# Linear attention and two dense layers on one core: other tile widths, smaller weight pieces, and a first tile begun unit by unit

## The chip, the cores and the metric

The kernel runs on one core of a Trainium2 chip. The metric is the device time of one execution in microseconds, the median over several runs. The engines are TensorE (PE in the profile, with PEld for its weight loads), VectorE (DVE), ScalarE (ACT), GpSimd (POOL) and SyncE (SP), which issues most of the DMAs.

## What is computed

The inputs are q, k and v of shape (4, 8, 576, 64), and two pairs of weights, w_in (512 x 2048) and w_out (2048 x 512). All are f32.

```
q_s = softmax of q over its 64 features       k_s = softmax of k over its 576 positions
kv  = k_s^T v  (64 x 64 for each head)        a   = q_s kv
x   = a as 2304 tokens x 512                  (4 batches x 576 positions, 8 heads x 64)
y   = softplus(x @ w_in) @ w_out              layer 1
out = elu(y @ w_in2) @ w_out2                 layer 2, f32, 2304 x 512
```

## The kernel before

**Precision.** A product of f32 values is made of three matmuls in the type f32r: high part by high part, high by low, low by high. Weights and activations are therefore split: ScalarE copies the value into an f32r tile (`w_high` L339, `split_high_part` L377), and another engine subtracts this from the value (`w_low` L298 on POOL, `split_low_part` L577 and `split_g` L595 on VectorE).

**Attention.** The work is cut into 16 units, one for each batch and pair of heads (128 features). A unit goes through all engines. VectorE finds the maxima of k and q (`k_maximum` L519, `q_maximum`), TensorE transposes the column maximum and broadcasts it (`k_max_transpose` L698, `k_max_broadcast` L702 by way of `k_maximum_whole` L526 and max_diag), VectorE and POOL subtract, ScalarE takes exponentials, and POOL multiplies q by the reciprocal sums (`q_multiply` L294). TensorE then transposes q (`q_transpose` L707), forms kv (`kv_product` L715) and, after `kv_normalise` L558, the product x of 576 columns in two halves (`x_product` L731). ScalarE copies x to its place in the tile xy with a permutation of the columns (`xT_copy` L365). The four units of batch 0 come first, alone. Those of batches 1 to 3 are spread over the first three tiles of layer 1, one in four steps (`UNIT_AT` L48).

**The layers.** Each layer has six tiles of T = 384 tokens, and a tile has 16 steps, one for each block f of 128 hidden features. In a step TensorE makes `hidden` (L737: 12 matmuls of 384 columns into one of two h banks) and then, for the block two steps earlier, `down` (L756, layer 1: 12 matmuls of 384 columns into four y banks) or `down_out` (L776, layer 2: 9 matmuls of 512 columns, with 128 tokens as the weight operand). Between them ScalarE runs three passes for softplus (L393) or two for elu (L405), and VectorE makes g_hi, g and g_lo (L602 to L622). `hidden` of a step waits until g of two steps before is done, and `down` waits for g_hi and then, for its last four matmuls, for g_lo.

**Weights.** Each layer's weights come in 16 pieces of 512 KB, through three buffers, from SP's queue (`load_piece` L221). A piece is cast by ScalarE and its low part made by POOL, and only then is its buffer free. In the first tile of layer 1 POOL makes one piece a step behind the unit's q operation (`units` L306). The second layer's pieces follow in the last tile of layer 1, into the same weight tiles. SP's queue is a list written out by hand (L236 on), in which loads of k, q, v and pieces alternate, and some wait until a unit has released its buffer. Tiles 1 to 4 of layer 1 and the later tiles of layer 2 are loops, and the other tiles are written out.

**Output.** ScalarE and VectorE copy the three y banks of a tile of layer 2 to a stage, and SP stores each 128 x 512 block with one DMA.

Of the kernel before, what the change touches and what calls it, by code (L numbers as in the profile page):

```python
# [15 lines left out]
def build(nc, q, k, v, w_in, w_out, w_in2, w_out2, out):  # L34
# [7 lines left out]
    HALF = S // 2  # L42
    T = 384
    TILES = B * S // T
    MB = T // P
    WC = 2 * P
    WP = 2 * (DF // WC)
    UNIT_AT = (0, 4, 8, 12)  # L48
    assert D == 64 and DM == PAIRS * P and S == J * SP and TILES == 6 and len(UNIT_AT) == PAIRS


    q_dram = q.rearrange("b (g h) (p j) d -> b g h p j d", h=2, j=J)
    k_dram = k.rearrange("b (g h) (p j) d -> b g p h (j d)", h=2, j=J)
    v_dram = v.rearrange("b (g h) (p j) d -> b g h p j d", h=2, j=J)

    with ExitStack() as ctx:
# [3 lines left out]
        def bank(name):  # L60
            return ctx.enter_context(nc.psum_tensor(name, [P, 512], F32))
# [3 lines left out]


        w1_hi = sb("w1_hi", [P, KB, DF], F32R)
        w1_lo = sb("w1_lo", [P, KB, DF], F32R)
        w2_hi = sb("w2_hi", [P, FB, DM], F32R)
        w2_lo = sb("w2_lo", [P, FB, DM], F32R)  # L70

        xy = sb("xy", [P, KB, B * S])

        x_hi = sb("x_hi", [P, KB, T], F32R)
        x_lo = sb("x_lo", [P, KB, T], F32R)

        hidden_act = sb("hidden_act", [P, 3 * T])
        fold = hidden_act[:, 0:2 * T].rearrange("p (i t) -> p i t", i=2)
        g = hidden_act[:, 2 * T:3 * T]
        g_hi = sb("g_hi", [P, 2, T], F32R)  # L80
        g_lo = sb("g_lo", [P, 2, T], F32R)

        W = J * 2 * D
        V1 = D + 1
        ubuf = sb("ubuf", [P, 4 * W + 2 * J * V1])
        kb = [ubuf[0:SP, i * W:(i + 1) * W].rearrange("p (h j d) -> p h j d", h=2, j=J) for i in (0, 1)]
        qb = [ubuf[0:SP, i * W:(i + 1) * W].rearrange("p (j h d) -> p j h d", h=2, j=J) for i in (2, 3)]
        vb = ubuf[0:SP, 4 * W:4 * W + 2 * J * V1].rearrange("p (h j d) -> p h j d", h=2, j=J)


        for u in (2, 3):
            kb.append(xy[0:SP, 2 * u - 4, S:S + W].rearrange("p (h j d) -> p h j d", h=2, j=J))
            qb.append(xy[0:SP, 2 * u - 3, S:S + W].rearrange("p (j h d) -> p j h d", h=2, j=J))
# [816 lines left out]
```

## Time and profile before

| what | us |
|---|---|
| median of three runs (lowest 887.75, highest 888.91) | 887.79 |
| the profiled execution's own time | 888.83 |
| its span, from the first to the last instruction | 887.0 |
| PE busy | 861.9 |
| DVE busy | 483.8 |
| ACT busy | 362.4 |
| POOL busy | 124.5 |

The span and the busy times belong to one profiled execution, whose own time lies 1.0 us above the median. An engine's busy time is the time in which at least one of its instructions runs. Matmuls overlap, so the duration of one (338 ns on the average for 384 columns) is longer than the distance from one start to the next, and paces are read from starts. In the stretches a column gives each engine's busy us and its count of instructions, then the granted TensorE clock as a share of 2.4 GHz, the DMA share and GB/s. "u" and "y" are PSUM banks of units and of the down pass, "h" those of the hidden pass.

### The profile page before, as it was taken

To read this page: it belongs to the slowest core of one execution; us is meant where nothing else is said; L and a number is where in the kernel's file an instruction comes from. 1 tells how busy PE (TensorE), PEld (TensorE's weight loads), DVE (VectorE), ACT (ScalarE), POOL (GpSimd) and SP (SyncE) were. 2 spreads that over 40 slices of the span, in tenths; PEclk is the share of its full clock that TensorE was granted. 3 is DMA by queue.
4 is the path that set the end of the run, shared out by engine and by line. 5 is a ranking of instruction groups with operands and counts; after the bars stand their busy time and mean duration, and the time that the engine had idled before them with its cause. 6 is when DMAs were issued, how large, how long until landed. Compare 5 with 4: busy or idle time off the path is not lost.

```text
span 887.0 us, 13337 instructions
## 1 busy us (share of the span) xinstructions
PE 861.9 (97%) x4912; PEld 808.3 (91%) x4912; DVE 483.8 (55%) x834; ACT 362.4 (41%) x681; POOL 124.5 (14%) x74
## 2 busy tenths in 40 slices
PE   4799999999999999999999999999999999999998
PEld 3688899999999999999999999999999999998997
DVE  7799976567555434434777534434434434434333
ACT  3765564555555334334565323223223223223222
POOL 4555411111110000000454300000000000000000
PEclk9699999999999999999999999999999999999999
DMA  9634411122102000000232001000000000000000
GB/s 208 169 101 135 116 41 41 43 64 55 40 13 72 1 1 1 0 0 0 72 121 93 24 1 37 1 1 33 3 0 26 9 0 24 12 0 24 12 0 35
DMA packets 60739, 36.12 MB, mean 41 GB/s; under 512 B 38944, under 2 KB 58400, under 8 KB 60704
## 3 DMA queue, kind: packets, MB, share of 16 engines
q1 hardware_dynamic: 59520, 35.36, 14.6%
q10 hardware_dynamic: 1184, 0.30, 0.2%
q8 instruction: 21, 0.34, 0.2%
q14 instruction: 14, 0.11, 0.0%
HBM read 30.93 MB, written 4.72 MB: 40 GB/s over the span
## 4 chain that ended last, share of the span: by engine, by line
PE 90%; issue 4%; DVE 4%; ACT 1%; DMA 1%; ACTq 0%; DVEq 0%
PE h L747 29%; PE y L782 15%; PE h L752 14%; PE y L766 14%; PE y L786 7%; PE y L770 7%; PE u L734 1%; PE u L727 1%; DVE k_max L523 1%; DMA ubuf<-in_q_dram 1%; PE u L711 1%; DVE g_hi L606 1%; DVE hidden_act L609 0%; DVE q_stat L543 0%; DVE ubuf L556 0%
## 5 line engine op out<-in xcount | busy, mean ns | idle before, releaser
L747 PE MATMUL h<-x_hi,w_hi 128*128 128x384 f32 x768 | 259.4, 338 | 0.7 <-DVE hidden_act L609 0.7
L747 PE MATMUL h<-x_hi,w_lo 128*128 128x384 f32 x768 | 259.1, 337 | 0.0
L617 DVE SCALAR_TENSOR_TENSOR g_hi<-hidden_act,h 128x384 fp32r<-128x384 f32 x96 | 53.2, 554 | 220.6 <-PE y L786 199.9
L599 DVE TENSOR_TENSOR g_lo<-hidden_act,g_hi 128x384 fp32r<-128x384 f32 x192 | 161.1, 839 | 20.0
L752 PE MATMUL h<-x_lo,w_hi 128*128 128x384 f32 x768 | 164.2, 334 | 0.0
L409 ACT ACTIVATE hidden_act<-h 128x384 f32<-128x384 f32 x96 | 47.2, 492 | 280.4 <-PE h L752 280.3
L747 PEld LDWEIGHTS h<-x_hi,w_hi 128*128 128x128 f32 x768 | 144.7, 188 | 5.0 <-POOL w_lo L304 0.9
L747 PEld LDWEIGHTS h<-x_hi,w_lo 128*128 128x128 f32 x768 | 144.6, 188 | 3.9
L752 PEld LDWEIGHTS h<-x_lo,w_hi 128*128 128x128 f32 x768 | 136.0, 188 | 0.5
L766 PE MATMUL y<-g_hi,w_hi 128*128 128x384 f32 x384 | 134.7, 351 | 0.0
L766 PE MATMUL y<-g_hi,w_lo 128*128 128x384 f32 x384 | 128.8, 335 | 0.0
L606 DVE SCALAR_TENSOR_TENSOR g_hi<-h,hidden_act 128x384 fp32r<-128x384 f32 x96 | 53.4, 556 | 128.9 <-PE y L770 102.6
L782 PE MATMUL y<-w_lo,g_hi 128*128 128x512 f32 x288 | 113.3, 393 | 0.0
L782 PE MATMUL y<-w_hi,g_hi 128*128 128x512 f32 x288 | 113.2, 393 | 0.0
L398 ACT ACTIVATE hidden_act<-h 128x384 f32<-128x384 f32 x96 | 47.7, 497 | 140.0 <-PE h L752 140.0
L786 PE MATMUL y<-w_hi,g_lo 128*128 128x512 f32 x288 | 83.8, 392 | 0.0
L770 PE MATMUL y<-g_lo,w_hi 128*128 128x384 f32 x384 | 82.1, 334 | 0.0
L766 PEld LDWEIGHTS y<-g_hi,w_hi 128*128 128x128 f32 x384 | 72.1, 188 | 1.8
L766 PEld LDWEIGHTS y<-g_hi,w_lo 128*128 128x128 f32 x384 | 72.2, 188 | 0.6
L770 PEld LDWEIGHTS y<-g_lo,w_hi 128*128 128x128 f32 x384 | 68.0, 188 | 0.0
L786 PEld LDWEIGHTS y<-w_hi,g_lo 128*128 128x128 f32 x288 | 54.1, 188 | 12.4
L304 POOL TENSOR_TENSOR w_lo<-ubuf,w_hi 128x1024 fp32r<-128x1024 f32 x16 | 38.6, 2418 | 186.9 <-ACT w_hi L349 186.9
(92 smaller groups left out, 828.0 us busy)
## 6 DMA issues: line engine op xcount, KB each, us to landing
out_dram<-ubuf SPq DMA_DIRECT2D x18, 256.0 KB, 2.0
xy<-in_moe_w_in_dram SPq DMA_DIRECT2D x8, 512.0 KB, 4.1
xy<-in_moe_w_out_dram SPq DMA_DIRECT2D x8, 512.0 KB, 3.6
ubuf<-in_moe_w_in_dram SPq DMA_DIRECT2D x8, 512.0 KB, 3.3
ubuf<-in_moe_w_out_dram SPq DMA_DIRECT2D x8, 512.0 KB, 3.5
ubuf<-in_k_dram SPq DMA_DIRECT2D x14, 288.0 KB, 3.9
ubuf<-in_v_dram SPq DMA_DIRECT2D x28, 144.0 KB, 3.7
ubuf<-in_q_dram SPq DMA_DIRECT2D x26, 144.0 KB, 3.4
```

The costliest lines, as they stand in the source:

```text
L304: nc.gpsimd.tensor_tensor(lo, src, hi.bitcast(F32), ALU.subtract).then_inc(wlo_done, 1)
L398: nc.scalar.activation(a, h_bank[f % 2][:, 0:T], ACT.Abs).then_inc(folded, 1)
L409: nc.scalar.activation(a, h_bank[f % 2][:, 0:T], ACT.Relu, scale=-1.0).then_inc(folded, 1)
L599: nc.vector.tensor_tensor(g_lo[:, f % 2, :], g, g_hi[:, f % 2, :].bitcast(F32), ALU.subtract).then_inc(glo_done, 1)
L606: nc.vector.scalar_tensor_tensor(out=g_hi[:, f % 2, :], in0=h_bank[f % 2][:, 0:T], scalar=0.0, in1=fold[:, f % 2, :], op0=ALU.max, op1=ALU ...
L617: nc.vector.scalar_tensor_tensor(out=g_hi[:, f % 2, :], in0=fold[:, f % 2, :], scalar=-1.0, in1=h_bank[f % 2][:, 0:T], op0=ALU.add, op1=AL ...
L747: nc.tensor.matmul(h_bank[f % 2][:, 0:T], w[:, kk, cols], x_hi[:, kk, :], start=(kk == 0 and w is w1_hi), stop=False)
L752: last = nc.tensor.matmul(h_bank[f % 2][:, 0:T], w1_hi[:, kk, cols], x_lo[:, kk, :], start=False, stop=(kk == KB - 1))
L766: nc.tensor.matmul(y_bank[nb][:, 0:T], w[:, f, nb * P:(nb + 1) * P], g_hi[:, f % 2, :], start=(f == 0 and w is w2_hi), stop=False)
L770: last = nc.tensor.matmul(y_bank[nb][:, 0:T], w2_hi[:, f, nb * P:(nb + 1) * P], g_lo[:, f % 2, :], start=False, stop=(f == FB - 1))
L782: nc.tensor.matmul(y_bank[m][:], g_hi[:, f % 2, m * P:(m + 1) * P], w[:, f, :], start=(f == 0 and w is w2_hi), stop=False)
L786: return nc.tensor.matmul(y_bank[m][:], g_lo[:, f % 2, m * P:(m + 1) * P], w2_hi[:, f, :], start=False, stop=(f == FB - 1))
```

## The change

The kernel is rewritten with the same arithmetic for each value. These are the differences:

- Each layer has five tiles: 480, 512, 512, 400 and 400 tokens in layer 1, and 512, 512, 512, 384 and 384 in layer 2. All tiles are written out, without loops. In layer 2 a tile has three or four y banks.
- The weights of a layer come in 32 pieces of 256 KB, through four buffers in layer 1 and five in layer 2. In the first tile two pieces a step are cast and split, and POOL makes them ahead of the unit's q operation.
- The first four f blocks of the first tile are summed while batch 0 is worked (`hidden_part`). Once unit u has given its 128 rows of x, the 12 matmuls of four blocks that need these rows run, into the two h banks and the two unit banks. For these x_hi and x_lo come straight from PSUM (`x_first`, `x_first_low`). In the rest of the first tile a unit takes three steps.
- g_lo is made by POOL (`g_low`) instead of VectorE, behind the step's pieces and q operation, and g takes the place of the activation.
- Tokens are kept in the permuted order, so x is copied without a permutation (480 and 96 columns), and the store puts rows in place with one DMA for each run of at most 96 tokens.
- Units 0 to 3 have their own buffers for k and q, and units 0 to 2 for v, most of them in the room of weight tiles that are filled later.

```diff
-    T = 384
-    WC = 2 * P
-    UNIT_AT = (0, 4, 8, 12)
...
+    SIZES = [(480, 512, 512, 400, 400), (512, 512, 512, 384, 384)]
+    UNIT_AT = [(3, 6, 9, 12), (0, 4, 8, 12), (0, 4, 8, 12)]
...
+    ORDER = [
+        [("i", 0, 0), ("i", 0, 1), ("i", 0, 2), ("i", 0, 3), ("o", 0), ("o", 1),
+         ("i", 1, 0), ("i", 1, 1), ("i", 1, 2), ("i", 1, 3), ("o", 2), ("o", 3),
+         ("i", 2, 0), ("i", 2, 1), ("o", 4), ("i", 2, 2), ("o", 5), ("i", 2, 3), ("o", 6), ("o", 7),
+         ("i", 3, 0), ("i", 3, 1), ("o", 8), ("i", 3, 2), ("o", 9), ("i", 3, 3), ("o", 10), ("o", 11),
+         ("o", 12), ("o", 13), ("o", 14), ("o", 15)],
...
+    FIRST_SLOTS = {f: [2 * f + 4, 2 * f + 5] for f in range(14)}
...
+        raw = [[xy[:, 2 + i // 2, FREE + i % 2 * C:FREE + (i % 2 + 1) * C] for i in range(4)],
+               [ubuf[:, i * C:(i + 1) * C] for i in range(5)]]
...
+        def hidden_bank(n):
+            return u_bank[n - 2] if n in (2, 3) else h_bank[n % 2]
...
+            for what in ("k0", "v0", "k1", "q1", 0, "v1", "k2", "q2", 1, "v2", "k3", "q3", 2, "v3", 3,
+                         4, 5, 6, 7, 8, 9, "k4", "q4", 10, 11, 12, 13, "v4", 14, 15, "k5", "q5", 16, 17, 18, 19,
+                         "v5", "k6", "q6", 20, 21, 22, 23, 24, 25, "v6", "k7", "q7", 26, 27, 28, 29, 30, 31, "v7"):
...
+                    for b, j, p, n, c in runs(g, m):
+                        sp.dma_start(out_dram[b, j, p:p + n, :], ostage[c:c + n, m, :]).then_inc(out_done[m], 16)
...
+            def g_low(n, t):
+                pool.wait_ge(ghi_done, n + 1)
+                pool.wait_ge(g_done, n + 1)
+                nc.gpsimd.tensor_tensor(g_lo[:, n % 2, 0:t], fold[:, n % 2, 0:t], g_hi[:, n % 2, 0:t].bitcast(F32),
+                                        ALU.subtract).then_inc(glo_done, 1)
+            q_subtract(0)
             for u in range(PAIRS):
                 if u < PAIRS - 1:
+                    q_subtract(u + 1)
+                q_multiply(u)
+                w_low(0, u)
+            for g in range(2 * TILES):
+                for f in range(FB):
+                    if g == 0:
+                        for i in FIRST_SLOTS.get(f, ()):
+                            w_low(0, i)
+                    if g == TILES - 1:
+                        for what in LATER[f]:
+                            w_low(1, PLACE[1][what])
+                    if g == TILES:
+                        for what in LATER.get(FB + f, ()):
+                            w_low(1, PLACE[1][what])
+                    for u, at in units(g):
+                        if f == at:
+                            q_subtract(u)
+                        if f == at + 2:
+                            q_multiply(u)
+                    g_low(g * FB + f, size(g))
...
+            def x_first(u):
+                act.wait_ge(x_done, 2 * u + 1)
+                nc.scalar.copy(x_hi[:, u, 0:MAIN], x_product_at(u, 0)).then_inc(xhi_done, 1)
+                act.wait_ge(x_done, 2 * u + 2)
+                nc.scalar.copy(xy[:, u, MAIN:S], x_product_at(u, 1)).then_inc(xT_done, 1)
...
+            def softplus(n, t):
+                a = fold[:, n % 2, 0:t]
+                after_all(act, glo_done, n - 1)
+                nc.scalar.activation(a, hidden_bank(n)[:, 0:t], ACT.Abs).then_inc(folded, 1)
                 act.wait_ge(folded, n + 1)
...
+                    if g == 0 and f == 0:
+                        w_high(0, FIRST_SLOTS[0][0])
+                    if f == FB - 1 and g < 2 * TILES - 1:
+                        act.wait_ge(h_ready, n + 1)
+                        if g + 1 >= TILES:
+                            evacuated(act, g + 1)
+                        elif units(g):
+                            act.wait_ge(xT_done, copied(units(g)[-2][0], 1))
+                        if g == 0:
+                            act.wait_ge(xT_done, PAIRS)
+                        for kk in range(KB - 1 if units(g) else KB):
+                            split_high(g + 1, kk)
+                    (softplus if g < TILES else elu)(n, t)
+                    if f == 0 and g > 0:
+                        (y_copy if g <= TILES else out_copy)(g - 1)
+                    if g == 0:
+                        for i in FIRST_SLOTS.get(f, ()):
+                            if i > FIRST_SLOTS[0][0]:
+                                w_high(0, i)
+                    if g == TILES - 1:
+                        for what in LATER[f]:
+                            w_high(1, PLACE[1][what])
...
+            def x_first_low(u):
+                dve.wait_ge(xhi_done, u + 1)
+                nc.vector.tensor_tensor(x_lo[:, u, 0:MAIN], x_product_at(u, 0), x_hi[:, u, 0:MAIN].bitcast(F32),
                                         ALU.subtract).then_inc(xlo_done, 1)
...
-            def split_g(n, f):
-                dve.wait_ge(ghi_done, n + 1)
-                dve.wait_ge(g_done, n + 1)
-                nc.vector.tensor_tensor(g_lo[:, f % 2, :], g, g_hi[:, f % 2, :].bitcast(F32),
-                                        ALU.subtract).then_inc(glo_done, 1)
...
+            def softplus(n, t):
+                a, h = fold[:, n % 2, 0:t], hidden_bank(n)[:, 0:t]
                 dve.wait_ge(activated, n + 1)
                 after_all(dve, g_used, n - 1)
+                nc.vector.scalar_tensor_tensor(out=g_hi[:, n % 2, 0:t], in0=h, scalar=0.0, in1=a,
+                                               op0=ALU.max, op1=ALU.add).then_inc(ghi_done, 1)
+                dve.wait_ge(ghi_done, n + 1)
+                nc.vector.scalar_tensor_tensor(out=a, in0=h, scalar=0.0, in1=a,
+                                               op0=ALU.max, op1=ALU.add).then_inc(g_done, 1)
...
+            def hidden_part(kk):
+                pe.wait_ge(wlo_done, kk + 1)
+                for pair in ((0, 1), (2, 3)):
+                    pe.wait_ge(xhi_done, kk + 1)
+                    for f in pair:
+                        for w in (w_in_hi, w_in_lo):
+                            nc.tensor.matmul(hidden_bank(f)[:, 0:MAIN], w(0, kk)[:, f_cols(f)], x_hi[:, kk, 0:MAIN],
+                                             start=(kk == 0 and w is w_in_hi), stop=False)
+                    pe.wait_ge(xlo_done, kk + 1)
+                    for f in pair:
+                        last = nc.tensor.matmul(hidden_bank(f)[:, 0:MAIN], w_in_hi(0, kk)[:, f_cols(f)], x_lo[:, kk, 0:MAIN],
+                                                start=False, stop=(kk == KB - 1))
+                        if kk == KB - 1:
+                            last.then_inc(h_ready, 1)
...
+            k_max_transpose(0)
+            k_max_broadcast(0)
+            for u in range(PAIRS + 1):
+                if u:
+                    q_transpose(u - 1, 0)
+                    q_transpose(u - 1, 1)
+                if u < PAIRS - 1:
+                    k_max_transpose(u + 1)
+                if u < PAIRS:
+                    kv_product(u)
+                if u < PAIRS - 1:
+                    k_max_broadcast(u + 1)
+                if u:
+                    x_product(u - 1)
+                if u >= 2:
+                    hidden_part(u - 2)
+            hidden_part(PAIRS - 1)
+            down(0, 0)
+            down(0, 1)
+            for g in range(2 * TILES):
+                for f in range(4 if g == 0 else 0, FB + 1):
                     if f < FB:
+                        hidden(g, f)
+                    if f == 0:
+                        (down if g <= TILES else down_out)(g - 1, FB - 1)
+                    for u, at in units(g):
+                        if f == at + 4:
+                            x_product(u)
+                    for u, at in units(g):
+                        if f == at + 2:
+                            k_max_broadcast(u)
+                        if f == at + 3:
+                            q_transpose(u, 0)
+                            kv_product(u)
+                    if f >= 2:
+                        (down if g < TILES else down_out)(g, f - 2)
+                    for u, at in units(g):
                         if f == at + 1:
+                            if u == PAIRS:
+                                pe.wait_ge(g_done, 4)
+                            k_max_transpose(u)
                         if f == at + 3:
+                            q_transpose(u, 1)
+            down_out(2 * TILES - 1, FB - 1)
```

## Rows read from the trace of the kernel before

**Rows 1.** The page's first part: busy us (share of the span) xinstructions.
```profile
PE 861.9 (97%) x4912; PEld 808.3 (91%) x4912; DVE 483.8 (55%) x834; ACT 362.4 (41%) x681; POOL 124.5 (14%) x74
```

**Rows 2.** Stretches: busy PE, PEld, DVE, ACT, POOL; granted clock, DMA, GB/s.
```profile
0.00:37.00 37.00, 20.65 (x147) 15.35 (x148) 28.50 (x51) 17.78 (x30) 17.94 (x21) 0.85 0.99 207
37.00:125.00 88.00, 82.81 (x539) 77.67 (x539) 79.99 (x103) 53.91 (x93) 44.33 (x22) 0.99 0.38 107
416.00:485.00 69.00, 69.00 (x400) 68.95 (x399) 51.00 (x58) 40.75 (x71) 28.73 (x12) 1.00 0.29 92
...
30.00:39.20 9.20, 8.32 (x43) 6.68 (x44) 4.34 (x9) 7.21 (x15) 6.14 (x3) 0.50 0.42 100
```

**Rows 3.** Timeline of PE in layer 1: start us, us, instruction; 24 matmuls lie between.
```profile
302.91 0.33 PE L747 MATMUL h<-x_hi,w_hi 128*128 128x384 f32 x1
...
307.07 0.33 PE L747 MATMUL h<-x_hi,w_hi 128*128 128x384 f32 x1
```

**Rows 4.** Timeline of PE in layer 2, one step.
```profile
701.34 0.39 PE L782 MATMUL y<-w_hi,g_hi 128*128 128x512 f32 x1
...
702.72 0.85 PE L786 MATMUL y<-w_hi,g_lo 128*128 128x512 f32 x3
703.42 0.33 PE L747 MATMUL h<-x_hi,w_hi 128*128 128x384 f32 x1
...
705.52 0.39 PE L782 MATMUL y<-w_hi,g_hi 128*128 128x512 f32 x1
```

**Rows 5.** The chain of waits at the end: start us, us, what.
```profile
877.22 1.39 PE y L782 x6
...
879.30 1.36 PE y L782 x6
```

**Rows 6.** Timeline, first 46 us: k subtractions, first dense matmuls, third hidden block.
```profile
15.31 0.95 DVE L556 TENSOR_TENSOR ubuf<-ubuf,h 96x768 f32<-96x768 f32 x1
...
21.37 0.95 DVE L556 TENSOR_TENSOR xy<-xy,y 96x768 f32<-96x768 f32 x1
...
37.24 0.94 PE L747 MATMUL h<-x_hi,w_hi 128*128 128x384 f32 x1
...
38.30 0.52 PE L747 MATMUL h<-x_hi,w_hi 128*128 128x384 f32 x1
38.62 0.52 PE L747 MATMUL h<-x_hi,w_lo 128*128 128x384 f32 x1
...
44.98 0.33 PE L752 MATMUL h<-x_lo,w_hi 128*128 128x384 f32 x1
```

**Rows 7.** Waits of PE from 0 to 125 us: us in total, times, longest.
```profile
PE u L705 <- DVE max_diag L533: 4.5, 3, 1.5
```

**Rows 8.** Timeline of DVE and POOL in the first tile.
```profile
62.83 5.63 DVE L599 TENSOR_TENSOR g_lo<-hidden_act,g_hi 128x384 fp32r<-128x384 f32 x1
...
63.31 4.74 POOL L304 TENSOR_TENSOR w_lo<-xy,w_hi 128x1024 fp32r<-128x1024 f32 x2
...
68.38 0.24 DVE L530 TENSOR_REDUCE k_stat<-u 128x1 f32<-128x96 f32 x1
...
69.98 0.56 DVE L599 TENSOR_TENSOR g_lo<-hidden_act,g_hi 128x384 fp32r<-128x384 f32 x1
```

**Rows 9.** Line L705 on PE: first in tile 0; in tile 1 (two a unit).
```profile
47.31 0.35 PE L705 MATMUL u<-max_diag,ones 128*96 128x128 f32 x1 [1.47 <-DVE max_diag L533]
...
L705 PE MATMUL u<-max_diag,ones x8: 271/272/272, 130.7 to 189.8; 128*96 128x128 f32 x8
```

**Rows 10.** Groups of instructions by line: mean ns of one behind the busy us.
```profile
L606 DVE SCALAR_TENSOR_TENSOR g_hi<-h,hidden_act 128x384 fp32r<-128x384 f32 x96 | 53.4, 556 | 128.9 <-PE y L770 102.6 <-ACT hidden_act L402 26.2
L402 ACT ACTIVATE hidden_act<-hidden_act 128x384 f32<-128x384 f32 x96 | 50.5, 526 | 3.0
...
L304 POOL TENSOR_TENSOR w_lo<-xy,w_hi 128x1024 fp32r<-128x1024 f32 x16 | 38.0, 2389 | 3.6 <-ACT w_hi L349 3.6
...
L292 POOL TENSOR_TENSOR ubuf<-ubuf,q_stat 96x768 f32<-96x768 f32 x14 | 20.6, 1472 | 100.6 <-DVE q_stat L538 100.6
```

More of the change, by code:

```diff
@@ L75, in build @@
[L75 to L93, printed above, removed]
-        vb0 = [vb, hidden_act[0:SP, 0:2 * J * V1].rearrange("p (h j d) -> p h j d", h=2, j=J)]
+        def shared(scratch, name, shape):
+            with nc.sbuf_tensor(scratch, [P, 4 * C], F32) as early:
+                pass
+            return early, sb(name, shape, F32R)
@@ L95, in build @@
+        g_lo = sb("g_lo", [P, 2, C], F32R)
+        ubuf = sb("ubuf", [P, 5 * C])
         k_max = sb("k_max", [SP, 2 * D])
@@ new lines, in copied, with runs, stored @@
+        def copied(u, part):
+            return u + 1 if u < PAIRS else PAIRS + 2 * (u - PAIRS) + part + 1
+        def runs(g, m):
+            made, c, end = [], start_of(g) + m * P, start_of(g) + (m + 1) * P
+            while c < end:
+                b, j, p = c // S, c % S // SP, c % SP
+                n = min(SP - p, end - c)
+                made.append((b, j, p, n, c - start_of(g) - m * P))
+                c += n
+            return made
+        def stored(g, m):
+            return 16 * sum(len(runs(i, m)) for i in range(TILES, g) if m < blocks(i))
@@ L704, in k_max_broadcast, with q_transpose @@
+            def k_max_broadcast(u):
                 pe.wait_ge(diag_done, u + 1)
[L705 to L707 removed]
+                nc.tensor.matmul(maxima(u)[0:SP], ones[:], max_diag[:], start=True, stop=True).then_inc(bc_done, 1)
+            def q_transpose(u, part):
                 pe.wait_ge(qmul_done, u + 1)
[L709 to L712 removed]
+                if u < PAIRS and part == 0:
+                    after_all(pe, xhi_done, u)
+                    after_all(pe, xlo_done, u)
+                elif u < PAIRS:
+                    after_all(pe, xT_done, u)
+                elif part:
+                    pe.wait_ge(qT_done, 2 * u + 1)
+                elif u > PAIRS:
+                    pe.wait_ge(xT_done, copied(u - 1, 1))
+                first, end = (0, J - 1) if part == 0 else (J - 1, J)
+                for j in range(first, end):
+                    last = nc.tensor.transpose(q_turned(u, part)[:, (j - first) * SP:(j - first + 1) * SP],
+                                               qb[kq_at(u)][:, j].rearrange("p h d -> p (h d)"), ident[0:SP, 0:SP])
```

855 lines of the change are left out of this document (368 added, 487 removed).

## The prediction

> **What bounds the kernel now.** I read the page's busy shares first, then the stretches, then the waits of TensorE, then single matmuls. TensorE is busy 861.9 of 887.0 us [rows 1], and the stretches say where the other 25.1 lie [rows 2]: 16.4 in the first 37 us, while the four attention units of batch 0 are worked, and 5.2 between 37 and 125, the first tile. The rest is the end, where the last rows go out; between, TensorE has no gap. So only three things can move the time: what a column costs TensorE in the dense streams, when the dense stream starts, and the waits in the first tile. VectorE is 55% busy, the other engines less; they matter only where TensorE waits for them.
>
> What a column costs: in the middle of layer 1 a step of 24 matmuls of 384 columns takes 307.07 - 302.91 = 4.16 us, 173.3 ns each [rows 3]. In layer 2 six matmuls of 512 columns take 1.38 us and the 12 hidden matmuls of 384 beside them 2.10 us, 175 ns each [rows 4]. In the chain of waits the six take 1.39 us, 231.7 ns each, while hidden blocks alternate with them, and 1.36 us, 226.7 ns, behind the last hidden block [rows 5]. 173.3 x 512 / 384 is 231: by the former figure a column costs the same at either width, by the latter 2% less at 512.
>
> The first tile: dense work starts at 37.24 us at half the pace (0.32 us a matmul, the granted clock 0.50 of full speed from 30 to 39.2, the 1.2 GHz level [rows 2, 6]). TensorE then waits 4.5 us in three places for VectorE's max_diag [rows 7]. The reason: VectorE's g_lo, 0.56 us when it is alone, took 5.63 us while POOL made two w_lo pieces, and the unit's column maximum stood behind it [rows 8]. From the first broadcast of a unit in tile 0 (47.3) to the first in tile 1 (130.7) 83.4 us pass [rows 9]; between the later ones it is (189.8 - 130.7)/3 = 19.7 us a unit, so 78.8 for four. The excess is 4.6 us, and with the wait of 1.5 ahead of the first broadcast 6.1.
>
> **The change, part by part.** Reference point: span 887.0, profiled time 888.83, median of the three runs 887.79. I sum in span and subtract from the median; the profiled run lies 1.0 us above it.
>
> *Width of the tiles.* The columns that TensorE multiplies stay: 2304 tokens x 384 matmuls in layer 1, 2304 x 192 plus 864 matmuls of 512 in layer 2 (18 token blocks before and after). Only the number of matmuls falls, from 4320 to 3744. Layer 1 before: 2304 x 0.1733 = 399.3 us. After, 768 matmuls of 512, 384 of 480, 768 of 400: with 231.7 ns for 512 and a straight line to 173.3 at 384 (217.2, 180.8) this is 177.9 + 83.4 + 138.9 = 400.2; with 226.7 (213.4, 180.0) 174.1 + 81.9 + 138.2 = 394.2. The new form has no row. I take the middle, 229.2 ns, since 231.7 was seen in layer 2, where the 384 form itself pays 175 instead of 173.3: 397.2, a gain of 2.1 us (ends -0.9 and 5.1). Layer 2's hidden blocks: before 1152 x 0.175 = 201.6; after 576 x 0.2292 + 384 x 0.175 = 199.2, a gain of 2.4 (ends 0.9 and 3.8). Together **4.5 us**, ends 0 and 8.9.
> The Trainium skill, "TensorE: Matmul & The Clock Gate", section "Wait — 56ns, not 53.3ns?", gives the gap between matmuls at full clock as N/2.4 plus about 2.5 ns whatever N is; 384 columns would then take 162.5 ns and 512 215.8. The trace does not agree (173.3 and 227 to 232). By that rule the 576 matmuls fewer would give back 1.4 us where I put 4.5.
>
> *The start.* The unit chain runs on VectorE: about 6.1 us a unit, from one k subtraction to the next [rows 6]. New in it is x_first_low, about 0.7 us a unit (a 384-column VectorE pass is 0.56 [rows 10]). Unit 2's subtraction, at 21.37 before, now follows x_first_low(0), which needs the x product: about 22.4. Then, step by step: k_exp to 24.2; kv product 24.3 to 25.2; whole maximum to 26; x product of unit 1 to 28; hidden_part(0) 12 x 0.215 = 2.6 to 30.6; unit 3's k_exp to 30.7, its kv product and x product 2 to 33.4; hidden_part(1) to 36; q transposes, qT copies and x product 3 to 38.3; hidden_part(2) to 40.9, hidden_part(3) to 43.5. That is at full clock. The clock was at 0.50 from 30 to 39.2 although TensorE was busy 8.3 of 9.2 us there [rows 2], so some parts will run at 0.40 us a matmul; I add 3.5 us. The first f block is then ready (T0) after 41 of the 48 matmuls, 1.5 us before the end: T0 = 45.5, ends 42 (no slow part) and 51 (all slow). By T0 41 x 0.215 = 8.8 us of dense work are done. Before, the third hidden block ended near then [rows 6]: 36 matmuls, 6.2 us. **Gain 2.6 us**; ends 4.8 (at 42, against 23 matmuls, 4.0) and -1.6 (at 51, against 60, 10.4).
>
> *Waits of the first tile.* g_lo on POOL removes VectorE's blocked pass, and with it the 6.1 us of excess. In its place: POOL's queue has in each f step two w_lo pieces (half of 2.39, so 1.2 us each), a q operation in two steps of three (1.47), and g_lo last (512/1024 of 2.39, so 1.2) [rows 10]. From T0: three ScalarE passes and VectorE's g_hi take 2.6 us while 1.3 of matmuls are left, so down(0,0) waits 1.1; its low half waits 0.5 for POOL; down(0,1) waits 1.0 for the next g_lo, which stands behind two pieces; hidden(4) needs ten pieces, and the tenth is cast on ScalarE behind three softplus (8.4 us) and split on POOL at 10.8: another 1.5. That is 4 us. Later, in each unit, q_multiply stands behind the step's second piece: softplus 1.9, two casts 1.1, splits to 4.9, q_multiply to 6.4 after h_ready, and the q transpose is due at 5.6: 0.8 x 4 = 3.2. k_max_transpose waits for x_copy behind softplus and casts: 0.5 in all. Sum 7.7 against 6.1: **loss 1.6 us**; ends +4 (2 us of waits) and -6 (12). A step of 24 matmuls is 5.2 us and a unit adds 3.0 in three steps, so 18.6 us stand against POOL's own 7.2 + 3.6 + 2.9 = 13.7.
>
> *Hidden edits.* Pieces of 256 KB in four slots: a slot is free two steps, over 10 us, ahead of its next use. SP's waits for v5, k6 and q6 stand ahead of piece 20, which is cast two steps later; piece 26 behind q7 has one step: zero, unless a wait grows by 6 us. The wider softplus (some 1.9 us ScalarE from 0.53 a pass of 384, 1.4 VectorE, in a step of 5.5 [rows 10]) and g_lo (1.2 POOL) lie inside the two steps that the down pass is behind: zero, and if that cover goes, 0.5 to 1 us a step. The repeated tiles are written out and not looped: zero, since the last tile of layer 1 was written out before and has no gap [rows 2]. Contiguous x copies shorten ScalarE, which nobody waits for. At the end g_lo takes 0.9 instead of 0.56, and each token block goes out in two DMAs: **loss 0.5**, ends 0 and 1.
>
> Sum: 4.5 + 2.6 - 1.6 - 0.5 = 5.0 us: span 882.0, median 887.79 - 5.0 = **882.8 us**.
>
> **The rivals.**
> *A, POOL's queue becomes the bound of tile 0 (slower).* Everything that TensorE needs there passes one queue in order. If a step must wait for its own pieces, it lasts ScalarE's 3.0 us and then 2.4 + 1.2 + 1.5: 8.1 us, 6.6 in the step without a q operation, 22.8 a unit against 18.6. Four units lose 16.8, of which 3.7 are in my sum: 13 us more, 895.8. It decides once g_lo is over 4 us later than I place it (12 us is its due time after h_ready, 8 my estimate). For it: each piece chains ScalarE, POOL and the next DMA. Against: POOL has 4.9 us to spare in a unit.
> *B, a matmul carries a fixed cost and the clock rises early (faster).* 226.7 ns at 512 everywhere, 4.4 us more, and T0 = 42, 2.2 more: 876.2. For it: the end of the kernel [rows 5]. Against: the middle of layer 2 [rows 4].
> *C, the start gives nothing: the clock stays at its lower level through the parts.* T0 = 51: 4.2 us less, 887.0. For it: the granted clock of 0.50 in a stretch 90% busy [rows 2]. In this case the change does not do what its words say: the sums made unit by unit displace no idle time.
>
> **How the numbers follow.** My forecast 0.5, A 0.19, B 0.17, C 0.14. Runs of this kernel differ by 0.13%, so 0.2% (1.8 us: 886.0 and 889.6) is about what can be told from no change. Forecast: 0.46 faster, 0.03 same, 0.01 slower, its own range 878 to 887. A: 0.01 same, 0.18 slower. B: faster. C: 0.03 faster, 0.08 same, 0.03 slower. Sum 0.66 / 0.12 / 0.22. The unknown ends add up to 865 at best and 896 at worst; the range 873 to 890 leaves out about 0.17 of A's weight and a little below B.
>
> **What would show it.** Right: a first f block ready near 45 us; hidden matmuls of 512 columns 227 to 232 ns apart; no VectorE pass stretched to 4 us in tile 0; TensorE waits of 6 to 9 us between 45 and 125, put down to POOL's g_lo, w_lo or q operation; no wait after tile 0. Wrong: waits inside tiles 1 to 9, 512-column matmuls outside 226 to 233 ns, or hidden_part(3) ending before 41 or after 52 us.

## The result and the profile after

The changed kernel takes 879.27 us, the median of 4 runs (878.71 to 880.73), against 888.13 for the kernel before in 4 runs: ratio 0.9902, 95% interval 0.9885 to 0.9919, 8.9 us less. The profiled execution took 879.65 us, with a span of 877.9 us against 887.0. The forecast was 882.8 us with a range of 873 to 890: the direction and the range held, and the gain came out almost twice the forecast's 5.0. The time lies about half way between the forecast and rival B's 876.2.

The page's line of busy shares of the changed kernel:

```profile
PE 850.6 (97%) x4336; PEld 731.0 (83%) x4336; DVE 341.2 (39%) x570; ACT 337.9 (38%) x617; POOL 317.0 (36%) x267
```

Beside [rows 1], VectorE is busy 143 us less and POOL 193 us more, and TensorE is busy 11.3 us less for the same columns. That last number is the first sign of where the gain lies: it is no idle time won back, TensorE does its work in less time. Part of it is the clock of the start, as the next rows show.

The stretches of the changed kernel (us from and to, length, busy us and instructions of PE, PEld, DVE, ACT and POOL, granted clock, DMA share, GB/s):

```profile
0.00:37.00 37.00, 23.26 (x162) 17.31 (x163) 25.18 (x51) 14.05 (x25) 17.89 (x23) 1.00 0.70 146
37.00:125.00 88.00, 80.01 (x434) 64.98 (x433) 46.72 (x73) 51.67 (x96) 62.36 (x51) 1.00 0.47 122
30.00:39.20 9.20, 8.54 (x64) 6.79 (x64) 3.59 (x10) 3.47 (x8) 4.05 (x3) 1.00 0.18 51
```

Against [rows 2], TensorE's idle time in the first 37 us falls from 16.4 to 13.7 us, and that between 37 and 125 rises from 5.2 to 8.0: in sum it stays. The granted clock of the first 37 us is 1.00, where it was 0.85, and from 30 to 39.2 us 1.00 for 0.50. What TensorE waits for in the changed kernel, from 44 to 137 us, the first tile (total us, times, longest):

```profile
PE u L676 <- POOL ubuf L335: 2.0, 2, 1.1
PE h L727 <- POOL w_lo L341: 1.3, 1, 1.3
PE y L747 <- DVE g_hi L588: 1.2, 1, 1.2
PE u L676 <- POOL xy L335: 1.1, 1, 1.1
PE y L751 <- POOL g_lo L346: 1.1, 2, 0.8
PE u L661 <- DVE max_diag L520: 0.7, 1, 0.7
```

These are 7.3 us (the rounded lines give 7.4), and after them TensorE waits once more in the whole run (0.5 us, at the end). The 4.5 us for max_diag of [rows 7] have become 0.7; q transposes that stand behind POOL's q_multiply (L335) are new.

The dense paces, from the chain of the changed kernel that ended last: a 400-token tile of layer 1 (340 us), a 512-token tile of layer 2 (600) and a 384-token tile of layer 2 (820); start, us, line, count:

```profile
345.29 1.44 PE y L747 x8
...
602.26 1.81 PE h L727 x8
...
604.98 1.81 PE y L764 x8
...
821.96 1.41 PE h L727 x8
...
824.07 1.39 PE y L764 x6
```

At 400 columns eight matmuls take 1.44 us, 180.0 ns each. At 512 columns a hidden block's twelve take 2.72 us (602.26 to 604.98), 226.7 ns each, and eight take 1.81 us there and in the down pass behind it. Where a hidden block of 384 alternates with a down pass of 512, the old figures stand: 231.7 for 512 and 1.41 us for eight of 384, 176 each [rows 4, 5].

**Where the 9.1 us of span come from.** I cut both spans at the first hidden matmul of a tile. Where the cuts differ in tokens, I price the difference at the 173.3 ns of [rows 3]: 96 tokens of layer 1 are a quarter of a tile's 384 matmuls, 16.64 us.

| part | before | after | gain | gain, last down step with its tile |
|---|---|---|---|---|
| start and tile 0 (480 tokens) | 122.20 + 16.64 = 138.84 | 136.54 | 2.3 | 1.8 |
| rest of layer 1 (1824 tokens) | 357.52 - 16.64 = 340.88 | 338.19 | 2.7 | 3.1 |
| layer 2, first 1536 tokens | 267.60 | 260.65 | 6.95 | 6.4 |
| last 768 tokens and the end | 139.68 | 142.52 | -2.84 | -2.2 |

The matmuls at the cuts, of the kernel before and of the changed one (the spans end at 887.0 and 877.9):

```profile
122.20 0.33 PE L747 MATMUL h<-x_hi,w_hi 128*128 128x384 f32 x1
...
479.72 0.33 PE L747 MATMUL h<-x_hi,w_hi 128*128 128x384 f32 x1
...
747.32 0.33 PE L747 MATMUL h<-x_hi,w_hi 128*128 128x384 f32 x1
```

```profile
136.54 0.40 PE L727 MATMUL h<-x_hi,w_hi 128*128 128x512 f32 x1
...
474.73 0.39 PE L727 MATMUL h<-x_hi,w_hi 128*128 128x512 f32 x1
...
735.38 0.33 PE L727 MATMUL h<-x_hi,w_hi 128*128 128x384 f32 x1
```

At a cut the last down step of the tile before it is still to come, and these steps differ in length: 2.08 us before at every cut, and 2.60, 2.16 and 2.72 after (12 matmuls of 480, 400 and 512 columns). The last column puts each step with its own tile; it is the one to compare with the prediction.

### The profile page after: what moved, and what is told of

The parts are those of the page before. It is cut to its first block, busy times and chain, and to the rows that moved or that the text cites. A ratio compares the mean times of both kernels' runs of the same rounds, so it can differ in the third digit from the quotient of the medians.

```text
span 877.9 us, 11139 instructions
## 1 busy us (share of the span) xinstructions
PE 850.6 (97%) x4336; PEld 731.0 (83%) x4336; DVE 341.2 (39%) x570; ACT 337.9 (38%) x617; POOL 317.0 (36%) x267
## 4 chain that ended last, share of the span: by engine, by line
PE 92%; POOL 2%; DVE 2%; issue 1%; ACT 1%; DMA 1%; SPq 0%; POOLq 0%; DVEq 0%
PE h L727 29%; PE y L764 15%; PE y L747 14%; PE h L732 14%; PE y L768 7%; PE y L751 7%; PE u L695 1%; PE u L687 1%; POOL w_lo L341 1%; PE u L676 1%; PE y L695 1%; DMA early<-in_k_dram 1%; PE h L708 0%; POOL g_lo L346 0%; POOL ubuf L335 0%
## 5 line engine op out<-in xcount | busy, mean ns | idle before, releaser
L346 POOL TENSOR_TENSOR g_lo<-fold,g_hi 128x512 fp32r<-128x512 f32 (+3 forms) x160 | 188.8, 1180 | 478.4 <-DVE fold L601 288.8
L727 PE MATMUL h<-x_hi,w_hi 128*128 128x512 f32 (+3 forms) x464 | 172.0, 371 | 1.3 <-POOL w_lo L341 1.3
L727 PE MATMUL h<-x_hi,w_lo 128*128 128x512 f32 (+3 forms) x464 | 171.0, 369 | 0.0
L732 PE MATMUL h<-x_lo,w_hi 128*128 128x512 f32 (+3 forms) x464 | 114.1, 367 | 0.0
L727 PEld LDWEIGHTS h<-x_hi,w_hi 128*128 128x128 f32 x464 | 87.2, 188 | 13.7 <-POOL w_lo L341 1.7
L747 PE MATMUL y<-g_hi,w_hi 128*128 128x512 f32 (+2 forms) x240 | 91.0, 379 | 1.2 <-DVE g_hi L588 1.2
L747 PE MATMUL y<-g_hi,w_lo 128*128 128x512 f32 (+2 forms) x240 | 88.5, 369 | 0.0
L751 PE MATMUL y<-g_lo,w_hi 128*128 128x512 f32 (+2 forms) x240 | 59.6, 370 | 1.1 <-POOL g_lo L346 1.1
L727 PE MATMUL h<-x_hi,w_hi_last 128*128 128x512 f32 (+3 forms) x160 | 59.4, 371 | 0.0
L727 PE MATMUL h<-x_hi,w_lo_last 128*128 128x512 f32 (+3 forms) x160 | 59.0, 369 | 0.0
```

The lines of the kernel that those rows point to most:

```text
L346: nc.gpsimd.tensor_tensor(g_lo[:, n % 2, 0:t], fold[:, n % 2, 0:t], g_hi[:, n % 2, 0:t].bitcast(F32), ALU.subtract).then_inc(glo_done, 1)
L727: nc.tensor.matmul(hidden_bank(n)[:, 0:t], w(f // 4, kk)[:, f_cols(f)], x_hi[:, kk, 0:t], start=(kk == 0 and w is w_in_hi), stop=False)
L732: last = nc.tensor.matmul(hidden_bank(n)[:, 0:t], w_in_hi(f // 4, kk)[:, f_cols(f)], x_lo[:, kk, 0:t], start=False, stop=(kk == KB - 1))
L747: nc.tensor.matmul(y_bank[nb][:, 0:t], w(f)[:, nb * P:(nb + 1) * P], g_hi[:, n % 2, 0:t], start=(f == 0 and w is w_out_hi), stop=False)
L751: last = nc.tensor.matmul(y_bank[nb][:, 0:t], w_out_hi(f)[:, nb * P:(nb + 1) * P], g_lo[:, n % 2, 0:t], start=False, stop=(f == FB - 1))
```

## The experiments

Nine kernels ran, one of them twice. The sixth and the seventh start from the kernel before, the others from the changed one. Each ratio is to the kernel before on the same chip, whose medians there lay between 888.49 and 888.73.

**1. The unit-by-unit sums, moved behind the last unit.**

```diff
-                if u >= 2:
-                    hidden_part(u - 2)
-            hidden_part(PAIRS - 1)
+            for kk in range(KB):
+                hidden_part(kk)
```

> The changed kernel, with the four hidden_part calls moved behind the last unit, so that the sums of the first four f blocks no longer stand between the units. My theory: parts 0 to 2 fill time in which TensorE would wait; moved, the last unit ends about 1 us earlier (near 38.5 us), and the 48 matmuls end near 38.5 + 10.4 = 49, or 51 to 53 where the first run at the lower clock, against 44.8: 4 to 8 us slower than the changed kernel, 883 to 887. Rival (the start is the whole gain of 8.9 us): 9 us slower or more. Rival (the start gives nothing): within 1 us.

886.01 us (885.27 to 886.77), ratio 0.9970 [0.9958, 0.9983], with a span of 885.0, 7.1 us longer than the changed kernel's. The last x product and some of the 48 matmuls on its TensorE timeline, the first and the last among them:

```profile
38.10 2.31 PE L695 MATMUL y<-qT,kv 128*128 128x480 f32 x4 [0.58 <-ACT qT L397]
40.12 0.75 PE L708 MATMUL h<-x_hi,w_hi 128*128 128x480 f32 x1
...
41.87 1.00 PE L712 MATMUL h<-x_lo,w_hi 128*128 128x480 f32 x2
42.67 0.51 PE L708 MATMUL u<-x_hi,w_hi 128*128 128x480 f32 x1
...
51.48 0.59 PE L712 MATMUL u<-x_lo,w_hi 128*128 128x480 f32 x2
```

They end 7.1 us later than in the changed kernel (44.37 there, below), and the whole run is later by as much. The sums do fill idle time, so rival C (the start gives nothing) is out. The expectation's number held, and one step of it did not: the last unit was to end 1 us earlier, at 38.5, and ends at 40.12, where the changed kernel has it at 39.50 in spite of the sums in between. Its x product takes 2.31 us here and 1.24 in the changed kernel (the line at 38.48 below), about twice as long, as at the lower clock. So the sums also go with a faster pace of the units' own matmuls; how much of the 7.1 us that is was not tested apart.

The sums are worth 7.1 us to the changed kernel, and still its start is only 1.8 us ahead of the kernel before: without them its dense work starts at 40.12, and that of the kernel before at 37.24 [rows 6].

**2. g_lo back on VectorE.**

```diff
-                    g_low(g * FB + f, size(g))
...
                     (softplus if g < TILES else elu)(n, size(g))
+                    g_low(n, size(g))
```

The first line is POOL's; the last is in VectorE's list.

> The changed kernel, with g_lo made by VectorE again. My theory: at the end of the kernel 0.5 us is won back; in tile 0 VectorE's g_lo is blocked behind POOL's two pieces of 1.2 us each, which delays max_diag and g_hi, but the steps are 5.2 us long now: between 1 us faster and 3 us slower than the changed kernel. Rival (POOL's g_lo is what removed the 6.1 us of waits of the kernel before): 5 us slower or more. Rival (POOL's queue is the bound of tile 0): 3 us faster or more.

880.13 us (877.68 to 883.06), ratio 0.9917 [0.9898, 0.9937], span 875.9 in the profiled run, the lowest of its four: not to be told from the changed kernel. VectorE's longest g_lo pass in tile 0, and the two pieces of POOL that begin ahead of it, on the timelines of the two engines:

```profile
53.46 2.55 POOL L341 TENSOR_TENSOR w_lo<-xy,w_hi 128x512 fp32r<-128x512 f32 x2 [0.79 <-ACT w_hi L376]
```

```profile
55.09 1.44 DVE L599 TENSOR_TENSOR g_lo<-fold,g_hi 128x480 fp32r<-128x480 f32 x1
```

It is 1.44 us at most (0.66 in the median of tile 0) where it was 5.63 [rows 8]. VectorE's pass meets the second of two pieces of POOL, which are 256 KB pieces of about 1.3 us now, and ends 0.5 us behind it (56.53 and 56.01). The Trainium skill, "SBUF — State Buffer", section "Who interferes with whom", says that a VectorE instruction with two inputs in SBUF and a GpSimd one that reads SBUF share a port pair, and that the second to start waits until the first is done. This pass agrees. The old pass agrees in that it waited, and it waited longer than the section says: it starts at 62.83, while POOL's q operation is running (61.87 to 63.34), and ends at 68.46, behind two more pieces that POOL began after it [rows 8]. The q operation in the kernel before:

```profile
61.87 1.47 POOL L292 TENSOR_TENSOR ubuf<-ubuf,q_stat 96x768 f32<-96x768 f32 x1 [5.44 <-DVE q_stat L538]
```

So the move of g_lo to POOL gains nothing here that can be told from the noise: with the smaller pieces and longer steps of tile 0, g_lo on VectorE loses at most 0.8 us. TensorE's waits in tile 0 are 8.2 us in place of 7.3, and none of them is for max_diag or g_lo. Nor does the move keep VectorE free. In the changed kernel, with g_lo on POOL, another pass of VectorE is stretched:

```profile
60.46 2.92 DVE L520 TENSOR_SCALAR max_diag<-ident,k_stat 128x128 f32<-128x128 f32 x1
```

That pass takes 0.29 us in the median, POOL works without a break from 58.14 to 63.29, and TensorE's wait of 0.7 us for max_diag stands behind it.

**3. q operation ahead of the step's pieces on POOL.**

```diff
                 for f in range(FB):
+                    for u, at in units(g):
+                        if f == at:
+                            q_subtract(u)
+                        if f == at + 2:
+                            q_multiply(u)
                     if g == 0:
```

The same lines behind the pieces go.

> The changed kernel, with POOL's q operations placed ahead of the step's two weight pieces, as in the kernel before. My theory: the three waits of 0.9 to 1.1 us of the q transposes in tile 0 go: 3 us faster than the changed kernel, 876.3. Rival (the pieces come later by a q operation, and TensorE waits for w_lo or g_lo instead): within 1 us, with waits put down to POOL's w_lo or g_lo.

876.35 us (875.69 to 876.73), ratio 0.9861 [0.9845, 0.9878], span 874.9. A second set of runs on another chip gave 874.95 (874.67 to 876.72), ratio 0.9849 [0.9836, 0.9863], span 874.9.

> The kernel of e3 unchanged, beside e9 on the same chip: 876.3.

TensorE's waits of the first tile lose the two lines of L676 (3.1 us) and that for max_diag (0.7); the others, 1.3 us for w_lo, 1.2 for g_hi and 1.1 for g_lo, stand as in the changed kernel.

Of the kernels that do the whole work this one has the lowest medians.

**4. Layer 2's narrow tiles first.**

```diff
-    SIZES = [(480, 512, 512, 400, 400), (512, 512, 512, 384, 384)]
+    SIZES = [(480, 512, 512, 400, 400), (384, 384, 512, 512, 512)]
```

> The changed kernel, with layer 2's tiles in the order 384, 384, 512, 512, 512. My theory (a tile in which 384-column and 512-column matmuls alternate pays 231.7 and 176 ns, a tile of 512 alone 226.7): the slower pace moves to the first two tiles of layer 2 and the last three keep 226.7; the time stays within 1 us of the changed kernel. Rival (the pace depends on the place in the kernel): 231.7 in the last tiles whatever their width, 3 us slower.

879.75 us (878.87 to 880.73), ratio 0.9906 [0.9889, 0.9922], span 877.1. The chain at 500 us (a 384-token tile) and at 640 (a 512-token tile):

```profile
503.74 1.39 PE y L764 x6
...
642.96 1.81 PE h L727 x8
...
645.68 1.81 PE y L764 x8
```

231.7 ns at 512 columns goes with the 384-token tile and 226.7 with the 512-token tile, wherever in layer 2 it stands. It is no matter of the place in the kernel.

**5. Other widths in layer 1** (one run).

```diff
-    SIZES = [(480, 512, 512, 400, 400), (512, 512, 512, 384, 384)]
+    SIZES = [(480, 496, 456, 432, 440), (512, 512, 512, 384, 384)]
```

> The changed kernel, with layer 1's tiles 480, 496, 456, 432 and 440 columns wide instead of 480, 512, 512, 400 and 400. It measures what a matmul costs at each width in tiles where both passes have it. Theory F (a fixed cost of 32 cycles of 2.4 GHz, as 512 at 226.7 ns and 400 at 180.0 say): 220.0 ns at 496, 203.3 at 456, 193.3 at 432, 196.7 at 440; columns and matmuls stay in number, so the time stays within 1.5 us of the changed kernel. Theory P (in proportion, 13/12 of the cycles, as 480 at 216.6 and 384 at 173.3 say): 223.9, 205.8, 195.0, 198.6, and 2 to 3 us more.

884.77 us, span 883.0, 5.1 more than the changed kernel. The chain in the tiles of 432 and of 440 tokens:

```profile
351.38 1.57 PE y L747 x8
...
431.83 1.60 PE y L747 x8
```

These are 196.2 and 200.0 ns; a whole step of 24 matmuls, hidden block and down pass, gives 195.8 and 200.0. Read between the units' matmuls, 496 columns take about 223 ns and 456 between 206 and 210. Neither law holds everywhere: a fixed cost of 13.3 ns beside the columns gives 193.3 and 196.7 at 432 and 440, and the time in proportion to the columns 195.0 and 198.6, which is nearer. The widths 384, 400 and 512 (173.3, 180.0 and 226.7) all three take N / 2.4 GHz and 13.3 ns; 432, 440, 480 (217) and 496 take 16 to 17 ns on top of N / 2.4 GHz, and 456 up to 20. Why is open. With these paces layer 1 takes 5 to 6 us more than in the changed kernel, which accounts for the 5.1.

**6. The kernel before, with a down pass in layer 2 of 384 columns** (one run).

```diff
...
-                        nc.tensor.matmul(y_bank[m][:], g_hi[:, f % 2, m * P:(m + 1) * P], w[:, f, :],
+                        nc.tensor.matmul(y_bank[m][:, 0:T], g_hi[:, f % 2, m * P:(m + 1) * P], w[:, f, 0:T],
...
```

The other lines narrow the low matmuls and the copies of the y banks in the same way; the last 128 of the 512 output columns are left out.

> The kernel before, with the down pass of layer 2 making only the first 384 of 512 output columns (the rest is left out), so that all dense matmuls of layer 2 are 384 wide. Theory M (the surcharge of layer 2 comes from alternating two widths): hidden and down matmuls at 173.3 ns, a step 21 x 0.1733 = 3.64 us instead of 4.19, about 835.5 us. Rival (the surcharge belongs to layer 2 or to its down pass): hidden matmuls stay at 175 to 176 and the down pass above 173.3, a step of 3.67 to 3.70, 838 to 841 us.

839.14 us, span 837.1. A step of its layer 2 in the chain:

```profile
701.38 1.39 PE h L747 x8
...
703.47 1.04 PE y L782 x6
...
705.02 1.39 PE h L747 x8
```

With one width, all 21 matmuls take 173.3 ns (3.64 us a step), the hidden ones too: the 176 of the kernel before was a cost of the mixture. The total is 3.6 us above what the expectation gives and inside the rival's range, but the pace is what the two differ in, and it is the theory's. TensorE's waits add up to 24.2 us in this run and to 21.6 in the kernel before, which is most of the 3.6; why they grew was not tested.

**7. The kernel before, with g_lo on POOL alone.**

```diff
+            def g_low(n, f):
+                pool.wait_ge(ghi_done, n + 1)
+                pool.wait_ge(g_done, n + 1)
+                nc.gpsimd.tensor_tensor(g_lo[:, f % 2, :], g, g_hi[:, f % 2, :].bitcast(F32),
+                                        ALU.subtract).then_inc(glo_done, 1)
...
```

It is called behind the units' operations and pieces of each step, and VectorE's pass is left out.

> The kernel before with one part of the change alone: g_lo made by POOL, behind the step's q operation and weight piece. The prediction's reading (VectorE's g_lo, blocked by POOL's pieces, causes the 6.1 us of waits of tile 0): 4 to 6 us faster than before. Rival (the size of the pieces and the order of the unit's steps cause them, since the changed kernel is as fast with g_lo on VectorE): within 1 us of before, with the waits put down to POOL's g_lo or w_lo, or max_diag still late.

886.21 us (885.13 to 886.55, 9 runs), ratio 0.9971 [0.9961, 0.9980], span 884.2: 2.5 us gained, between the two expectations. A line of TensorE's waits, and the pass of VectorE behind it:

```profile
PE u L719 <- DVE max_diag L550: 1.8, 1, 1.8
```

```profile
43.21 3.98 DVE L550 TENSOR_SCALAR max_diag<-ident,k_stat 128x128 f32<-128x128 f32 x1
```

The max_diag wait falls from 4.5 us in three places [rows 7] to 1.8 in one, and the end of the kernel pays 0.4 for g_lo. So the move takes 2.7 us of wait away in the old kernel. The 1.8 that are left are VectorE held up at another pass: max_diag itself, never over 0.29 us in tile 0 of the kernel before, lasts from 43.21 to 47.19 here, while POOL works from 42.34 to 47.11 without a break.

**8. q first, weight pieces a step earlier, and the last stores on two queues.**

```diff
-    FIRST_SLOTS = {f: [2 * f + 4, 2 * f + 5] for f in range(14)}
+    EARLY = (4, 5, 6)
+    FIRST_SLOTS = {0: [4, 5, 6, 7], **{f: [2 * f + 6, 2 * f + 7] for f in range(1, 13)}}
...
+        def on_act(g, m, i):
+            return g == 2 * TILES - 1 and (m == 1 or (m == 2 and i))
...
```

> The changed kernel with three edits: POOL's q operations ahead of the pieces (as e3, 3 us), three pieces instead of one cast ahead of the first softplus so that each later step has pieces one step earlier (2 us of the 3.6 us that TensorE waits between the first f block and hidden(4)), and the stores of the last tile divided between the queues of SP and ScalarE (1 us). My theory: 872 to 874. Rival (POOL or ScalarE has no room for the earlier pieces): 876 as e3, or slower.

877.61 us (874.65 to 880.48), ratio 0.9876 [0.9857, 0.9895], span 875.1: no better than the third kernel and above the 872 to 874 of the expectation. A line of TensorE's waits, and ScalarE's timeline where it begins:

```profile
PE u L675 <- ACT xy L417: 3.6, 2, 2.2
```

```profile
97.44 0.62 ACT L391 CAST w_hi<-xy 128x512 fp32r<-128x512 f32 x1 [0.97 <-DMA xy<-in_moe_w_out_dram]
...
98.97 0.69 ACT L417 COPY xy<-u 128x480 f32<-128x480 f32 x2
```

The wait for the tenth piece is gone, but ScalarE now comes to its casts before their DMA has landed, and the x copy stands behind them. The split stores work: from the end of VectorE's last copy to the end of the span 3.6 us (871.50 to 875.1), where the third kernel has 4.1.

**9. The same, with early pieces in the first two steps only.**

```diff
-    FIRST_SLOTS = {0: [4, 5, 6, 7], **{f: [2 * f + 6, 2 * f + 7] for f in range(1, 13)}}
+    FIRST_SLOTS = {0: [4, 5, 6, 7], 1: [8, 9], **{f: [2 * f + 4, 2 * f + 5] for f in range(3, 14)}}
```

The diff is against the eighth kernel.

> As e8, but only the pieces of the first two steps come early, and from step 3 on each step has the pieces that it has in the changed kernel, so that ScalarE no longer waits for a DMA ahead of x_copy. My theory: the 3.6 us of waits of k_max_transpose in e8 go, the 1.3 us wait of hidden(4) stays away: 873 to 875, under e3. Rival (the early pieces were not what delayed x_copy): the waits stay and the time is 876 to 878.

876.47 us (876.15 to 877.23), ratio 0.9867 [0.9852, 0.9882], span 874.6: the third kernel's time and not the 873 to 875 expected. A line of its waits, and two of the matmuls behind that wait:

```profile
PE y L765 <- POOL w_lo L346: 1.9, 1, 1.9
```

```profile
59.37 0.60 PE L765 MATMUL y<-g_hi,w_hi 128*128 128x480 f32 x1
59.77 0.60 PE L765 MATMUL y<-g_hi,w_lo 128*128 128x480 f32 x1
```

ScalarE's late copy is gone, and so is the wait of hidden(4) for the tenth piece. In its place the third down pass waits 1.9 us for the eleventh, which POOL makes behind a q operation (54.80 to 56.27); behind it the matmuls run 0.40 us apart instead of 0.217 for a while (the granted clock was 0.52 from 59 to 62 us, and TensorE had been busy 7.1 of the 9 us before), so that this wait cost more than its length. Neither order of the pieces was without a wait.

## Why the prediction was right, and where its sum was off

**Width: the mis-sized step.** The step was "Layer 2's hidden blocks: before 1152 x 0.175 = 201.6; after 576 x 0.2292 + 384 x 0.175 = 199.2, a gain of 2.4", with the down pass taken as unchanged. The three wide tiles gained 6.4 (6.95 at the cuts). Their hidden blocks take 3 x 192 x 0.2267 = 130.6 us where four old tiles took 4 x 192 x 0.175 = 134.4, a gain of 3.8. Their down passes gain too, 576 matmuls from 231.7 to 226.7 ns, 2.9 us; together 6.7. I had both figures in the rows [rows 5] and read 226.7 as a thing of the kernel's end. It belongs to matmuls that don't alternate with another width: the fourth experiment shows it moving with the tiles, and the sixth shows the 384 side. Why a change of width costs some 5 ns for each matmul of 512 and 2 to 3 for each of 384 no run here shows.

In layer 1 the forecast's 2.1 stands beside 3.1 in the four later tiles. At 226.7 and 180.0 ns these come to 768 x 0.2267 + 768 x 0.1800 = 312.3 us against 1824 / 384 tiles x 384 x 0.1733 = 316.1, so 3.8. About 1 of it is paid back by the units: four steps of tile 1 with a unit last 24.9 us where 96 matmuls at 226.7 ns are 21.8, so a unit costs 3.15 us, for 3.03 in the kernel before, and tiles 1 and 2 hold eight of them. Part of that is the same surcharge: behind a unit's narrower matmuls a down pass of 512 runs at 231 ns (seven matmuls from 222.73 to 224.35).

Rival B had the price right for this part (226.7 everywhere, 4.4 us more than the forecast; the width gained 9.5 us, and B gives it 8.9), if not for its whole time: it needed T0 at 42. That the time still fell inside the range is in part luck: the width gave 5.0 us more than its term, start and waits 0.8 more, and the end took 1.7 more. The Trainium skill, "TensorE: Matmul & The Clock Gate", section "Wait — 56ns, not 53.3ns?", gives N / 2.4 GHz and a constant. The form holds at 384, 400 and 512 columns, with 13.3 ns for the page's 2.5, and not at the other widths measured here.

**The start.** From the changed kernel's TensorE timeline, the first part, the last x product and the last sum, and from ScalarE's the first softplus:

```profile
28.82 0.75 PE L708 MATMUL h<-x_hi,w_hi 128*128 128x480 f32 x1
29.36 0.60 PE L708 MATMUL h<-x_hi,w_lo 128*128 128x480 f32 x1
29.76 0.45 PE L708 MATMUL h<-x_hi,w_hi 128*128 128x480 f32 x1
30.05 0.38 PE L708 MATMUL h<-x_hi,w_lo 128*128 128x480 f32 x1
...
38.48 1.24 PE L695 MATMUL y<-qT,kv 128*128 128x480 f32 x4 [0.66 <-ACT qT L397]
...
44.37 0.59 PE L712 MATMUL u<-x_lo,w_hi 128*128 128x480 f32 x2
```

```profile
43.48 0.57 ACT L429 ACTIVATE fold<-h 128x480 f32<-128x480 f32 x1 [2.70 <-PE h L712]
```

hidden_part(0) was forecast to start at 28.0 and starts at 28.82; ScalarE's first softplus starts at 43.48, so T0 is 43.4 and not 45.5. The chain at full clock, 42, was 1.4 short: 0.8 for the first part's start and some 0.6 for three matmuls that come 0.54, 0.40 and 0.29 us apart and not 0.217. The 3.5 us for the lower clock were the wrong part: from 30.05 on the matmuls of the parts keep the full pace, and the pace of half is seen in the first ones alone.

**The waits of tile 0.** Forecast 7.7, measured 7.3, most of it one by one: down(0,0) 1.20 (1.1), its low half 0.29 (0.5), down(0,1) 0.78 (1.0), hidden(4) 1.34 (1.5), then three q transposes at 0.90, 1.08 and 1.07 (0.8 each, four forecast). The x copy's 0.5 did not come, and 0.67 for max_diag, not forecast, did. The third experiment shows that the q transposes wait for q_multiply behind the pieces: with it moved ahead, these 3.1 us go, the 0.67 go too, and the span falls by 3.0.

The reason for the other side, "g_lo on POOL removes VectorE's blocked pass, and with it the 6.1 us of excess", stands only in part. The seventh experiment shows that the move takes 2.7 of the 4.5 us of wait away in the old kernel; max_diag is held up in g_lo's place, for 3.98 us there and 2.92 in the changed kernel. The second shows no wait for g_lo on VectorE in the new one. That the wait for max_diag is 0.67 us in the new one and not 4.5 is thus left to the smaller pieces, the longer steps and the order of the unit's steps, which were not tested apart.

Start and waits together were to give 2.6 - 1.6 = 1.0 and gave 1.8. T0 2.1 earlier and waits 0.4 smaller would give 3.5; half a microsecond of the missing 1.7 is the dearer unit (4 x 0.12), the rest I can't place.

**The end.** Forecast a loss of 0.5, measured 2.2. The end of the changed kernel, on the timeline of all engines:

```profile
870.56 0.47 PE L764 MATMUL y<-w_hi_last,g_hi 128*128 128x512 f32 x1 [0.51 <-POOL g_lo L346]
...
872.20 3.04 SPq L314 DMA_DIRECT2D out_dram<-ubuf  x6
...
872.99 0.69 DVE L582 COPY ubuf<-y 128x512 f32<-128x512 f32 x1 [3.73 <-PE y L768]
```

and that of the kernel before:

```profile
883.01 1.84 SPq L271 DMA_DIRECT2D out_dram<-ubuf  x3
883.66 0.69 DVE L593 COPY ubuf<-y 128x512 f32<-128x512 f32 x1 [2.57 <-PE y L786]
```

The 0.5 was to hold both g_lo's longer pass and the two DMAs of a block. The wait for g_lo alone is 0.5. What I had put at next to nothing is that SP issues the six stores one behind the other: from the end of VectorE's last copy to the end of the span there are 4.2 us (873.68 to 877.9) instead of 2.65 (884.35 to 887.0), so 1.6 more. About 1.0 of it is SP's queue: its last store is issued at 874.8, 1.1 us behind that copy, and at 884.5, 0.2 behind it, in the kernel before. The eighth experiment wins 0.5 back with a second queue. The other half microsecond lies between the last issue and the end (3.0 us for 2.5), and no run shows why.

**The rivals and the sums.** A, POOL's queue as the bound of tile 0, did not come: a unit of tile 0 takes 19.9 us (from the first broadcast at 63.43 to the last at 123.10 are three units), against 18.6 at full pace and the 22.8 of A. Behind the first blocks only q_multiply, in one step of three, comes late. The signs that were named for a right forecast came: 7.3 us of waits in the first tile, no VectorE pass of 4 us there, and 226.7 ns at 512 columns. The prediction's best case is a slip: its ends give 17.7 us off 887.79, so 870 and not 865; nothing else rests on it.

## What to carry to other kernels

Two matmul widths that alternate can cost more than either alone: before mixing widths, or when a row of the trace shows two paces for one shape, look at what runs between. Take a tile width from measured paces (here 384, 400 and 512 were cheap, 432, 440 and 480 dearer), and price the last stores of a kernel by their number too, not by their bytes alone. In a queue served in order, the operation that TensorE waits for goes first, and what has two steps of slack behind it.

## What the runs showed of the hardware that was not expected

- The pace of an f32r matmul over its width is no straight line: 173.3 (384), 180.0 (400), 195.8 (432), 200.0 (440), 217 (480) and 226.7 ns (512).
- Two widths that alternate cost about 5 ns more for each matmul of 512 columns (231.7 for 226.7) and 2 to 3 ns for each of 384 (176 for 173.3).
- A VectorE pass that meets POOL can be held up over several POOL instructions in a row: 5.63 us for 0.56 (g_lo, the kernel before), 3.98 and 2.92 for 0.29 (max_diag, the seventh kernel and the changed one). In the second kernel a pass got through behind the one piece that was running (1.44 for 0.66).
- The record of the granted clock and the pace can disagree. The stretches of the first experiment's kernel read:

```profile
30.00:40.00 10.00, 7.91 (x44) 5.17 (x43) 3.21 (x9) 3.34 (x8) 3.69 (x3) 1.00 0.19 55
40.00:43.00 3.00, 3.00 (x10) 2.57 (x9) 0.66 (x1) 1.22 (x3) 1.28 (x1) 1.00 0.00 1
```

The granted clock is 1.00 in both, but its matmuls of 480 columns from 41.87 to 42.67 (two of them) lie 0.40 us apart, which is 480 columns at the 1.2 GHz level. TensorE had been busy 7.9 of the 10 us before. The Trainium skill, "TensorE: Matmul & The Clock Gate", section "Seeing it yourself", warns that clock events in a trace have been unreliable; this case agrees for the start, and in the ninth kernel record and pace fit (0.52 where the starts lie 0.40 apart); so the clock is better read from the distance of the starts.
